# Parameters spread by a small matmul, two loads later, a home of its own for the third w1 piece, and a low part in three pieces, in an attention, routing and MLP kernel

## The chip, the cores and the metric

The kernel runs on one core of one Trainium2 chip. The metric is the time of one execution on the device in microseconds (us), as the median of several runs. A core has five engines with instruction streams of their own: PE (TensorE, matmuls), DVE (VectorE), ACT (ScalarE), POOL (GpSimd) and SP (SyncE, which only issues transfers). They wait for one another through semaphores: `wait_ge(s, n)` holds an engine's stream until the semaphore s has reached n.

## The reference, cut to what matters

```python
# attention: batch 4, heads 8, 768 positions, head size 64
scores = q @ k.T / 8
is_global = pos[None, :] < n_global                # 8
is_local = (rel >= 0) & (rel < n_local)            # 96
scores += -slopes[h] * dist                        # per head
a = softmax(where(is_global | is_local, scores, -1e9))
x = (a @ v) as rows: 3072 tokens x 512

# routing: 8 experts, each takes 384 tokens, greedily by the largest logit
for e in range(8):
    out[mask_e] = relu(x[mask_e] @ w1[e]) @ w2[e]  # 512 -> 1024 -> 512

# dense part over all 3072 rows
h = x @ w_in                                       # 512 -> 2048
out = (max(h, 0) + alpha * min(h, 0)) @ w_out      # 2048 -> 512
```

## The kernel before, in words

**Three stages.** The first stage is attention. It works through 24 tiles of 128 query rows, 8 heads each. Since only 8 global and 96 local keys count, a tile needs one or two blocks of 128 keys. The second stage is a short routing stage for the first expert. The third is a loop of eight trips, one an expert, in which the 384 rows of an expert are gathered, sent through its two weight matrices and straight on through the dense part, and scattered to the output. Every matrix product of the third stage is made as three matmuls, high times high, high times low and low times high: a float32 value is kept as a rounded high part (`hi`, made by ACT) and the rest (`lo`, made by POOL or DVE).

**The start.** SP loads the parameters n_global and n_local to one partition (`none`), then the q and k rows of the first tile, then both parameters again to all 128 partitions (`nraw`, L218 and L219), then v and the gate weights `wg`. DVE turns the one-partition copy into a flag, `windowed`, at L381. Each engine reads the flag and branches: the short body is the general path (any parameters), the `Else` body the windowed path that runs here. On DVE the general path's code stands in the stream between the branch (L397) and the code that runs. In the `Else` body DVE first waits for `nraw`, casts it to `nf` (L373), makes the distance tables from it (L498 to L502) and the bias tables (L505, L508), and copies the transposed keys from PSUM (L474). PE makes the transposes of q and k (L600) and some matmuls that only keep it busy (`keep_warm`, L605), and then the first scores (L621), which wait for the keys that DVE copied. POOL splits the dense weights w_in and w_out into high and low parts (`split`, L274 and L276) in 32 pieces of 128x512; it issues the loads of the first two pieces right after the flag (L283) and makes its first split after `s_const`, which DVE gives at L518.

**A trip** has 24 slots. `h s` is the product that makes hidden block s, and `a s` the product that adds it to the outputs. Slots 0 to 7 belong to the expert and slots 8 to 23 to the dense part. A list, `ORDER`, holds them written out; every engine walks it:

```text
h0 h1 h2 a0 h3 a1 h4 a2 h5 a3 h6 a4 h7 a5 a6 a7 | h8 h9 h10 a8 h11 a9 ... h23 a21 a22 a23
```

Each `h s` of the expert reads one 128-column piece of w1. Its pieces come through two staging buffers, and their high and low parts have two homes (`w1s`, piece c in home c % 2). So ACT makes the high part of piece 2 (`hi_w1`, L966) only after `h0` has read piece 0, and POOL then makes its low part (`split_w1`, L904). At the end of a trip POOL makes the low parts of the next trip's pieces 2 and 3, between the three scatters of the output rows (`store_rows`, L930).

**The dense hidden block** of slot s goes: PE makes it in PSUM, ACT makes two Relu copies (L1003 and L1004, the buffers `g32` and `neg`), DVE joins them (L1281), ACT rounds to the high part (L1007), POOL makes the low part, 128 x 384 (L943), and PE's `a s` reads both in three groups of 128 columns. POOL's low part of slot s also frees a half of `g32` for ACT's Relu copies of slot s + 2.

**Routing for the next expert** runs inside the trip. DVE compares in halves (L1113), PE sums (`sums`, L1327 and L1330) and DVE goes on from the sums. The tables `READY`, `HALF` and `SUMMED` say at which slot each step stands on DVE and on PE. Step 2's comparison stands on DVE at h2 and h3.

Of the kernel before, what the change touches and what calls it, by code (L numbers as in the profile page):

```python
# [18 lines left out]
F32 = mybir.dt.float32  # L19
# [8 lines left out]
P = 128  # L28
# [6 lines left out]
def attention_moe_mlp(nc, q, k, v, n_global, n_local, w_gate, w1, w2, w_in, w_out, alpha, out):  # L35
# [21 lines left out]
    with ExitStack() as top:  # L57
# [14 lines left out]
        with ExitStack() as ctx:  # L72
# [37 lines left out]
            lgp = keyi[:, :].rearrange("p (s h e) -> p s h e", s=2, h=H)  # L110
            wgz = part(DC * 2 * NE).rearrange("p (c x) -> p c x", c=DC)
# [31 lines left out]
            s_one = sem("parameters_for_the_flag_loaded", ctx)  # L143
            s_far = sem("distances_ready", ctx)
# [57 lines left out]
            def _(sp):  # L202
# [15 lines left out]
                sp.dma_start(nraw[:, 0:2], n_global.bitcast(I32).rearrange("(a c) -> a c", a=1).broadcast_to((P, 2))).then_inc(s_par, 16)  # L218
                sp.dma_start(nraw[:, 2:4], n_local.bitcast(I32).rearrange("(a c) -> a c", a=1).broadcast_to((P, 2))).then_inc(s_par, 16)  # L219
# [4 lines left out]
                with sp.If(flag < 1):  # L224
                    with sp.Fori(0, H) as h:
# [13 lines left out]
                with sp.Else():  # L239
# [3 lines left out]
                    load_k(1)  # L243
                    for g in range(TT + 2):
# [17 lines left out]
            def _(pool):  # L262
# [19 lines left out]
                for n in range(2):  # L282
                    pool.dma_start(stage[:, n, :], pieces[n][0]).then_inc(s_stage[n], 16)  # L283
                flag = pool.value_load(windowed[0:1, 0:1], min_val=0, max_val=1)
                with pool.If(flag < 1):
                    for n in range(len(pieces)):
                        split(n)
                with pool.Else():
                    pool.wait_ge(s_const, 1)
                    for n in range(len(pieces)):  # L290
                        split(n)
# [65 lines left out]
            def _(dve):  # L357
# [7 lines left out]

                dve.wait_ge(s_iot, 1)
# [30 lines left out]
                with dve.If(flag < 1):  # L397
# [4 lines left out]
                    dve.wait_ge(s_ldv[0], 16)  # L402
# [55 lines left out]
                with dve.Else():  # L458
# [37 lines left out]
                    parameters()  # L496
# [58 lines left out]
            def _(pe):  # L555
# [41 lines left out]
                with pe.Else():  # L597
# [5 lines left out]
                    def keep_warm(n):  # L603
                        for _ in range(n):
                            pe.matmul(psO[:, 0:P], ident[:], ident[:], start=True, stop=True, skip_group_check=True)  # L605
# [46 lines left out]

                    pe.wait_ge(s_ldq, 16)
# [3 lines left out]
                    keep_warm(5)  # L657
# [43 lines left out]
        with ExitStack() as ctx:  # L701
# [4 lines left out]
            g32 = sbuf("g32", [P, 2, CAP], F32, ctx)  # L706
            neg = sbuf("neg", [P, CAP], F32, ctx)
# [84 lines left out]
            t_gr = sem("dense_hidden_ready", ctx)  # L792
# [663 lines left out]
```

## Time and profile before

| what | value |
| --- | --- |
| median of three runs | 1116.32 us (1115.12 to 1117.23) |
| profiled execution, its own time | 1115.24 us |
| span of the profiled execution | 1113.5 us |
| PE busy | 1071.3 us (96%) |
| DVE, ACT, POOL busy | 604.6, 465.4, 451.7 us |
| TensorE clock, mean granted share | 0.979 |

The span runs from the first instruction of the program to the last. The profiled execution's own time holds the span and what lies around it. Matmuls overlap in the trace: one of 384 columns is drawn 0.33 us long while the next one starts 0.17 us later, so that two starts compared say more than busy time. Times of the trace count from the span's start. "<-" in a waiting row names who ended the idle time; "issue" stands there when the profile shows nobody.

### The profile page before, as it was taken

The numbers are of one execution on the slowest core, as the hardware profiler recorded it, in microseconds if no ns is written. First come the engines' busy times: TensorE is split into PE (matmuls) and PEld (weight loads), VectorE is DVE, ScalarE is ACT, GpSimd is POOL, SyncE is SP. The second block draws the span as 40 slices with busy tenths as digits, with TensorE's granted clock in tenths as the row PEclk, the third lists the DMA queues.
The fourth block names the chain that finished last, engine by engine and source line by source line (L and its number), as shares of the span: only waits on it lengthen the run. The fifth ranks groups of instructions, "written<-read, shape, count | busy, mean of one in ns | idle before, by whom it ended". The sixth has DMA issues, their size and how long they took to land.

```text
span 1113.5 us, 22525 instructions
## 1 busy us (share of the span) xinstructions
PE 1071.3 (96%) x7929; PEld 963.7 (87%) x7929; DVE 604.6 (54%) x1713; ACT 465.4 (42%) x1138; POOL 451.7 (41%) x415
## 2 busy tenths in 40 slices
PE   6999999679999999999999999999999999999997
PEld 5888888569988998898989898989998899889996
DVE  5887877574463646454555456445554555551211
ACT  5877777013334333433343343333433433243332
POOL 3777200036225622562354245424632463156222
PEclk9999999579999999999999999999999999999999
DMA  6788653023011401230222022111301130114000
GB/s 153 210 223 230 168 146 100 12 86 96 1 39 48 122 0 39 73 95 0 60 79 68 2 73 94 38 37 47 102 20 38 47 108 15 38 47 122 2 1 29
DMA packets 132988, 80.98 MB, mean 73 GB/s; under 512 B 83780, under 2 KB 116548, under 8 KB 132932
## 3 DMA queue, kind: packets, MB, share of 16 engines
q1 hardware_dynamic: 126532, 59.29, 19.9%
q0 software_dynamic: 6400, 20.98, 5.8%
q8 instruction: 32, 0.52, 0.2%
q14 instruction: 24, 0.20, 0.1%
HBM read 67.66 MB, written 12.58 MB: 72 GB/s over the span
## 4 chain that ended last, share of the span: by engine, by line
PE 40%; issue 25%; POOL 10%; DVE 4%; ACT 1%; DMA 0%; POOLq 0%; DVEq 0%; ACTq 0%
PE b_bank L1351 13%; PE b_bank L1353 12%; PE b_bank L1352 12%; POOL hT_lo L943 6%; POOL w_lo L908 2%; DVE onehot L1113 2%; POOL w_lo L904 1%; PE b_bank L1327 1%; PE b_bank L1316 1%; PE b_bank L1346 1%; POOL x_gathered L914 1%; DMA x_gathered<-x_rows,idx_next 0%; ACT w_hi L970 0%; DVE onehot L1091 0%; POOLq L942 0%
## 5 line engine op out<-in xcount | busy, mean ns | idle before, releaser
L943 POOL TENSOR_TENSOR hT_lo<-g,hT_hi 128x384 fp32r<-128x384 f32 x128 | 137.6, 1075 | 385.2 <-ACT hT_hi L1007 385.0
L1281 DVE SCALAR_TENSOR_TENSOR g<-neg,minus_slope,g 128x384 f32<-128x384 f32 x128 | 86.1, 673 | 213.9 <-ACT neg L1004 213.0
L1351 PE MATMUL b_bank<-yT_hi,wi_hi 128*128 128x384 f32 x512 | 175.8, 343 | 0.0
L1353 PE MATMUL b_bank<-yT_hi,wi_lo 128*128 128x384 f32 x512 | 172.2, 336 | 0.0
L1352 PE MATMUL b_bank<-yT_lo,wi_hi 128*128 128x384 f32 x512 | 171.6, 335 | 0.0
L1351 PE MATMUL b_bank<-wo_hi,hT_hi 128*128 128x512 f32 x384 | 153.7, 400 | 0.6
L1353 PE MATMUL b_bank<-wo_hi,hT_lo 128*128 128x512 f32 x384 | 151.6, 395 | 0.0
L1352 PE MATMUL b_bank<-wo_lo,hT_hi 128*128 128x512 f32 x384 | 151.2, 394 | 0.0
L1007 ACT ACTIVATE hT_hi<-g 128x384 fp32r<-128x384 f32 x128 | 67.3, 526 | 169.5 <-DVE g L1281 169.5
L1003 ACT ACTIVATE g<-b_bank 128x384 f32<-128x384 f32 x128 | 62.6, 489 | 173.0 <-PE b_bank L1353 161.4
L904 POOL TENSOR_TENSOR w_lo<-w_stage,w_hi 128x512 fp32r<-128x512 f32 x64 | 86.2, 1347 | 77.7 <-ACT w_hi L966 77.2
L908 POOL TENSOR_TENSOR w_lo<-w_stage,w_hi 128x512 fp32r<-128x512 f32 x64 | 96.3, 1505 | 51.5 <-ACT w_hi L970 51.5
L1113 DVE TENSOR_TENSOR onehot<-best,digit_thresholds 128x1536 bf16<-128x1536 f32 (+2 forms) x68 | 111.2, 1651 | 1.2
L315 ACT ACTIVATE arena<-arena 128x256 f32<-128x256 f32 (+1 forms) x192 | 91.7, 481 | 23.3 <-DVE arena L483 20.8
L1351 PEld LDWEIGHTS b_bank<-yT_hi,wi_hi 128*128 128x128 f32 x512 | 96.3, 188 | 3.3
L1352 PEld LDWEIGHTS b_bank<-yT_lo,wi_hi 128*128 128x128 f32 x512 | 96.2, 188 | 2.9
L1277 DVE SCALAR_TENSOR_TENSOR hT_lo<-b_bank,hT_hi 128x384 fp32r<-128x384 f32 x64 | 35.4, 556 | 113.4 <-ACT hT_hi L997 113.4
L1353 PEld LDWEIGHTS b_bank<-yT_hi,wi_lo 128*128 128x128 f32 x512 | 96.1, 188 | 0.0
L1351 PE MATMUL b_bank<-xT_hi,w_hi 128*128 128x384 f32 x256 | 87.1, 340 | 2.1 <-POOL w_lo L904 1.3
L1351 PE MATMUL b_bank<-hT_hi,w_hi 128*128 128x384 f32 x256 | 87.5, 342 | 0.1
L1353 PEld LDWEIGHTS b_bank<-wo_hi,hT_lo 128*128 128x128 f32 x384 | 72.0, 188 | 15.8
L1353 PE MATMUL b_bank<-hT_hi,w_lo 128*128 128x384 f32 x256 | 85.7, 335 | 0.0
(185 smaller groups left out, 2072.6 us busy)
## 6 DMA issues: line engine op xcount, KB each, us to landing
w_stage<-in_moe_w_dram SPq DMA_DIRECT2D x128, 256.0 KB, 3.1
arena<-in_q_dram SPq DMA_DIRECT2D x24, 256.0 KB, 3.2
arena<-in_k_dram SPq DMA_DIRECT2D x24, 256.0 KB, 4.2
arena<-in_v_dram SPq DMA_DIRECT2D x24, 256.0 KB, 3.6
x_rows<-arena SPq DMA_DIRECT2D x24, 256.0 KB, 2.4
stage<-in_moe_w_in_dram POOLq DMA_DIRECT2D x16, 256.0 KB, 4.2
stage<-in_moe_w_out_dram POOLq DMA_DIRECT2D x16, 256.0 KB, 3.9
arena<-in_v_dram SPq DMA_DIRECT2D x16, 32.0 KB, 2.8
```

Source lines behind the costliest of these rows:

```text
L315: act.activation(Sp[:, g % 2, h, at], Sp[:, g % 2, h, at], ACT.Exp, scale=-1.0, bias=nmax[:, g % 2, h:h + 1], accum_out=rsum[:, g % 2, h:h ...
L904: pool.tensor_tensor(w1s[1][:, c % 2], st1[:, c % 2], w1s[0][:, c % 2].bitcast(F32), ALU.subtract).then_inc(t_w1, 1)
L908: pool.tensor_tensor(w2s[1][:, c % 2], st2[:, c % 2], w2s[0][:, c % 2].bitcast(F32), ALU.subtract).then_inc(t_w2, 1)
L943: pool.tensor_tensor(hT[1][:, s % 3, :], g32[:, s % 2, :], hT[0][:, s % 3, :].bitcast(F32), ALU.subtract).then_inc(t_gr, 1)
L1003: act.activation(g32[:, s % 2, :], psH[s % 2][:, 0:CAP], ACT.Relu)
L1007: act.activation(hT[0][:, s % 3, :], g32[:, s % 2, :], ACT.Copy).then_inc(t_gh, 1)
L1113: return dve.tensor_tensor(onehot[:, a:z, 0:n], best[:, a:z].rearrange("p (t a) -> p t a", a=1).broadcast_to((P, z - a, n)), thrs[:, 0:n]. ...
L1277: dve.scalar_tensor_tensor(hT[1][:, s % 3, :], psH[s % 2][:, 0:CAP], 0.0, hT[0][:, s % 3, :].bitcast(F32), ALU.max, ALU.subtract).then_inc ...
L1281: dve.scalar_tensor_tensor(g32[:, s % 2, :], neg[:], minus_slope[:, g:g + 1], g32[:, s % 2, :], ALU.mult, ALU.add).then_inc(t_ga, 1)
L1351: pe.matmul(dst, stat[0], mov[0], start=first, stop=False)
L1352: pe.matmul(dst, stat[0], mov[1], start=False, stop=False)
L1353: return pe.matmul(dst, stat[1], mov[0], start=False, stop=last_)
```

## The change

It has these parts.

1. **Parameters.** DVE fills one row of `OTs` with ones. PE multiplies that row (one row of 128 weights) with the two parameter values on partition 0, so that both land on all 128 partitions in PSUM (semaphore `s_nf`), and DVE copies `nf` from there. The two loads to `nraw` remain in the general path alone.
2. **Order of the loads.** v and `wg` of the first tile are issued after q and k of the second tile. POOL issues the first two weight pieces after `s_const`, where it used to do so ahead of its branch.
3. **keep_warm** at the start has 2 matmuls for 5.
4. **w1.** The third piece has a home of its own, `w1_third`, in the memory of `g32` and `neg`. ACT makes its high part at the end of the trip before, as soon as the last low part of the dense hidden blocks is made; POOL its low part right then; POOL's three scatters follow without a split between them.
5. **First dense low part.** POOL's L943 of slot 8 becomes three instructions of 128 x 128, each with a semaphore step of its own, and `a8` waits for them one by one.
6. **Routing.** PE's sums of step 2 move from behind h4 to behind a2.

```diff
-                sp.dma_start(nraw[:, 0:2], n_global...broadcast_to((P, 2))).then_inc(s_par, 16)
-                sp.dma_start(nraw[:, 2:4], n_local...broadcast_to((P, 2))).then_inc(s_par, 16)
-                load_v(0)
-                sp.dma_start(wg[:], w_gate.rearrange("(c p) e -> p c e", p=P)).then_inc(s_wg, 16)
                 sp.wait_ge(s_flag, 1)
...
                     load_k(1)
+                    load_v(0)
+                    sp.dma_start(wg[:], w_gate.rearrange("(c p) e -> p c e", p=P)).then_inc(s_wg, 16)
...
                 with pool.Else():
                     pool.wait_ge(s_const, 1)
+                    first_pieces()
...
+                dve.memset(one_row, 1.0)
                 dve.wait_ge(s_iot, 1)
...
-                    parameters()
+                    dve.wait_ge(s_nf, 1)
+                    link(dve.tensor_copy(nf[:, 0:2], psT[1][:, 0:2]))
...
+                    pe.matmul(psT[1][:, 0:2], one_row, gate5[0:1, 0:2], start=True, stop=True, skip_group_check=True).then_inc(s_nf, 1)
                     pe.wait_ge(s_ldq, 16)
...
-                    keep_warm(5)
+                    keep_warm(2)
...
+            w1_third = [sbuf(f"w1_third_{n}", [P, DC, P], F32R, ctx) for n in ("hi", "lo")]
...
+            def w1_at(n, c):
+                return w1_third[n][:] if c == 2 else w1s[n][:, c % 2]
...
-            SUMMED = [("a", 22), ("a", 23), ("h", 4), ("h", 5), ("a", 5), ("a", 7), ("h", 11), ("h", 12), ("a", 11), ("a", 12),
+            SUMMED = [("a", 22), ("a", 23), ("a", 2), ("h", 5), ("a", 5), ("a", 7), ("h", 11), ("h", 12), ("a", 11), ("a", 12),
...
+                        if s == FC:
+                            for c in range(CT):
+                                at = slice(c * P, (c + 1) * P)
+                                pool.tensor_tensor(hT[1][:, s % 3, at], g32[:, s % 2, at], hT[0][:, s % 3, at].bitcast(F32), ALU.subtract).then_inc(t_gf if c < CT - 1 else t_gr, 1)
...
                         split_w1(r + 1, 2)
-                        store_rows(r, 0)
+                        for c in (0, 2, 1):
+                            store_rows(r, c)
                         split_w1(r + 1, 3)
-                        store_rows(r, 2)
-                        store_rows(r, 1)
...
+                hi_w1(0, 2)
...
-                        if what == "h" and s < 2:
-                            hi_w1(r, s + 2)
+                        if (what, s) == ("h", 1):
+                            hi_w1(r, 3)
...
+                    if not last:
+                        act.wait_ge(t_gr, 2 + GC * (r + 1))
+                        hi_w1(r + 1, 2)
                     act.wait_ge(t_free, r + 1)
...
-                        pe.wait_ge(t_gr, 2 + GC * r + s - FC + 1)
                         for c in range(CT):
+                            if s == FC and c < CT - 1:
+                                pe.wait_ge(t_gf, (CT - 1) * r + c + 1)
+                            elif s == FC or c == 0:
+                                pe.wait_ge(t_gr, 2 + GC * r + s - FC + 1)
```

The start of SP's stream, where the first loads are issued (`none` holds the parameters on one partition, `arena` q, k and v), before:

```order
L208 DMA arena<-in_q_dram 128x8x64
L211 DMA arena<-in_k_dram 128x8x64
L218 DMA nraw<-in_n_global_dram 128x2
L219 DMA nraw<-in_n_local_dram 128x2
L214 DMA arena<-in_v_dram 128x8x64
L221 DMA wg<-in_moe_w_gate_dram 128x4x8
L223 TENSOR_LOAD windowed [waits path_flag_ready]
...
L208 DMA arena<-in_q_dram 128x8x64 [waits q_transposed]
L211 DMA arena<-in_k_dram 128x8x64 [waits k_transposed]
```

The same place of SP's stream in the change:

```order
L210 DMA arena<-in_q_dram 128x8x64
L213 DMA arena<-in_k_dram 128x8x64
L221 TENSOR_LOAD windowed [waits path_flag_ready]
...
L210 DMA arena<-in_q_dram 128x8x64 [waits q_transposed]
L213 DMA arena<-in_k_dram 128x8x64 [waits k_transposed]
L216 DMA arena<-in_v_dram 128x8x64
L246 DMA wg<-in_moe_w_gate_dram 128x4x8
```

Only q and k are now issued ahead of the flag; `nraw` is gone from the path that runs, and v and `wg` stand behind the second q and k.

The end of a trip on POOL, from the last dense low part on (`w_lo` with L904 is a w1 piece, with L908 a w2 piece; `out_dram` is the scatter), before:

```order
L943 TENSOR_TENSOR hT_lo<-g,hT_hi 128x384 [waits dense_hidden_hi_ready]
L908 TENSOR_TENSOR w_lo<-w_stage,w_hi 128x512 [waits w2_hi_ready]
L903 REGISTER_ALU [waits tokens_of_this_expert_kept]
L904 TENSOR_TENSOR w_lo<-w_stage,w_hi 128x512 [waits w1_hi_ready]
L928 ISA
L930 DMA out_dram<-x_gathered,idx_now 3072x512 [waits out_rows_ready_scalar]
L903 REGISTER_ALU
L904 TENSOR_TENSOR w_lo<-w_stage,w_hi 128x512 [waits w1_hi_ready]
L928 REGISTER_ALU
L930 DMA out_dram<-x_gathered,idx_now 3072x512 [waits out_rows_ready_scalar]
L930 DMA out_dram<-x_gathered,idx_now 3072x512 [waits out_rows_ready_vector]
```

The same place on POOL in the change:

```order
L965 TENSOR_TENSOR hT_lo<-g,hT_hi 128x384 [waits dense_hidden_hi_ready]
L925 TENSOR_TENSOR w_lo<-w_stage,w_hi 128x512 [waits w2_hi_ready]
L920 REGISTER_ALU [waits tokens_of_this_expert_kept]
L921 TENSOR_TENSOR w_third_lo<-w_stage,w_third_hi 128x512 [waits w1_hi_ready]
L945 ISA
L947 DMA out_dram<-x_gathered,idx_now 3072x512 [waits out_rows_ready_scalar]
L945 REGISTER_ALU
L947 DMA out_dram<-x_gathered,idx_now 3072x512 [waits out_rows_ready_scalar]
L947 DMA out_dram<-x_gathered,idx_now 3072x512 [waits out_rows_ready_vector]
L920 REGISTER_ALU
L921 TENSOR_TENSOR w_lo<-w_stage,w_hi 128x512 [waits w1_hi_ready]
```

The third piece's low part stands where it stood, now in a tile of its own, and the fourth piece's has moved behind all three scatters.

PE's sums of step 2, with the last matmul of h4 (`xT_hi`) ahead of them and the first of a2 (`hT_hi`) behind, before:

```order
L1351 MATMUL b_bank<-xT_hi,w_hi 128x384
L1352 MATMUL b_bank<-xT_lo,w_hi 128x384
L1353 MATMUL b_bank<-xT_hi,w_lo 128x384
L1323 ISA
L1327 MATMUL b_bank<-is_best,onehot 128x8 [waits router_operand_ready]
L1327 MATMUL b_bank<-is_best,onehot 128x8 x23
L1351 MATMUL b_bank<-hT_hi,w_hi 128x384 [waits w2_ready,hidden_ready]
```

The same sums on PE in the change:

```order
L1376 MATMUL b_bank<-hT_hi,w_hi 128x384
L1377 MATMUL b_bank<-hT_lo,w_hi 128x384
L1378 MATMUL b_bank<-hT_hi,w_lo 128x384
L1348 ISA
L1352 MATMUL b_bank<-is_best,onehot 128x8 [waits router_operand_ready]
L1352 MATMUL b_bank<-is_best,onehot 128x8 x23
L1376 MATMUL b_bank<-xT_hi,w_hi 128x384 [waits hidden_ready,w1_ready]
```

They now stand between the last matmul of a2 and the first of h5, one product (a2) later.

## Rows read from the trace of the kernel before

**Rows 1.** The page, its part on busy time: engine, busy us, share, instructions.

```profile
PE 1071.3 (96%) x7929; PEld 963.7 (87%) x7929; DVE 604.6 (54%) x1713; ACT 465.4 (42%) x1138; POOL 451.7 (41%) x415
```

**Rows 2.** The timeline, first 18 us: start, length, engine, line, operation, idle before.

```profile
3.16 0.14 DVE L381 CAST windowed<-gate 1x1 int32<-1x1 f32 x1
...
4.78 2.04 PE L600 MATMUL a_bank<-ident,arena 128*128 128x128 f32 x8 [4.78 <-DMA arena<-in_q_dram]
...
9.78 0.17 DVE L373 CAST nf<-nraw 128x2 f32<-128x2 int32 x1 [6.48 <-issue]
...
12.91 2.08 PE L621 MATMUL a_bank<-arena 64*128 64x128 f32 x16 [3.96 <-DVE arena L474]
...
17.56 0.61 POOL L274 CAST wi_hi<-stage 128x512 fp32r<-128x512 f32 x1 [12.62 <-DVE arena L518]
```

**Rows 3.** The second load of `nraw` alone: length in ns, start, time to landing.

```profile
L219 SPq DMA_DIRECT2D nraw<-in_n_local_dram x1: 432/432/432, 3.5 to 3.5; - x1
...
DMA to landing us min/median/max: 4.3/4.3/4.3
```

**Rows 4.** Stretches: from:to, us, busy by engine, PEclk, DMA share, GB/s.

```profile
6.00:9.00 3.00, 2.95 (x14) 2.65 (x12) 0.00 (x0) 0.53 (x1) 0.00 (x0) 1.00 0.87 246
...
12.00:15.00 3.00, 2.09 (x17) 1.90 (x18) 2.27 (x14) 2.03 (x9) 0.00 (x0) 0.59 0.16 35
```

**Rows 5.** The timeline after attention: POOL's first work since the weight splits.

```profile
201.90 0.14 POOL L892 IOTA iota_e<- 128x8 f32 x1 [80.10 <-POOLq L72]
```

**Rows 6.** Waits over the whole span: us in total, times, longest us.

```profile
PEld b_bank L1351 <- POOL hT_lo L943: 2.6, 7, 0.4
...
PE b_bank L1351 <- POOL w_lo L904: 1.3, 7, 0.2
...
PE b_bank L1327 <- DVE onehot L1113: 0.9, 4, 0.3
```

**Rows 7.** The timeline of PE where h1 ends and h2 begins, third trip.

```profile
468.73 0.33 PE L1352 MATMUL b_bank<-xT_lo,w_hi 128*128 128x384 f32 x1
468.90 0.34 PE L1353 MATMUL b_bank<-xT_hi,w_lo 128*128 128x384 f32 x1
469.42 0.44 PE L1351 MATMUL b_bank<-xT_hi,w_hi 128*128 128x384 f32 x1 [0.18 <-POOL w_lo L904]
469.70 0.34 PE L1352 MATMUL b_bank<-xT_lo,w_hi 128*128 128x384 f32 x1
```

**Rows 8.** The timeline of DVE, ACT and POOL around the same place.

```profile
461.53 1.00 POOL L943 TENSOR_TENSOR hT_lo<-g,hT_hi 128x384 fp32r<-128x384 f32 x1 [2.84 <-ACT hT_hi L1007]
...
462.49 1.29 POOL L908 TENSOR_TENSOR w_lo<-w_stage,w_hi 128x512 fp32r<-128x512 f32 x1
...
463.58 0.60 ACT L1021 ACTIVATE x_gathered<-b_bank 128x512 f32<-128x512 f32 x1 [1.65 <-PE b_bank L1353]
...
468.34 0.56 DVE L1277 SCALAR_TENSOR_TENSOR hT_lo<-b_bank,hT_hi 128x384 fp32r<-128x384 f32 x1 [3.37 <-ACT hT_hi L997]
```

**Rows 9.** The timeline of PE around the sums of step 2, third trip.

```profile
479.76 0.34 PE L1353 MATMUL b_bank<-xT_hi,w_lo 128*128 128x384 f32 x1
480.28 0.76 PE L1327 MATMUL b_bank<-is_best,onehot 128*128 128x8 bf16 x24 [0.18 <-DVE onehot L1113]
```

**Rows 10.** The timeline of PE at the first matmuls of a8, third trip.

```profile
506.79 0.34 PE L1353 MATMUL b_bank<-yT_hi,wi_lo 128*128 128x384 f32 x1
507.19 0.50 PE L1351 MATMUL b_bank<-wo_hi,hT_hi 128*128 128x512 f32 x1
507.53 0.39 PE L1352 MATMUL b_bank<-wo_lo,hT_hi 128*128 128x512 f32 x1
507.76 0.40 PE L1353 MATMUL b_bank<-wo_hi,hT_lo 128*128 128x512 f32 x1
```

**Rows 11.** The timeline of POOL and ACT at the same place.

```profile
506.12 1.02 POOL L943 TENSOR_TENSOR hT_lo<-g,hT_hi 128x384 fp32r<-128x384 f32 x1 [8.22 <-ACT hT_hi L1007]
...
508.08 0.47 ACT L1003 ACTIVATE g<-b_bank 128x384 f32<-128x384 f32 x1
```

More of the change, by code:

```diff
@@ L224, in _ @@
                 with sp.If(flag < 1):
+                    sp.dma_start(nraw[:, 0:2], n_global.bitcast(I32).rearrange("(a c) -> a c", a=1).broadcast_to((P, 2))).then_inc(s_par, 16)
+                    sp.dma_start(nraw[:, 2:4], n_local.bitcast(I32).rearrange("(a c) -> a c", a=1).broadcast_to((P, 2))).then_inc(s_par, 16)
+                    sp.dma_start(wg[:], w_gate.rearrange("(c p) e -> p c e", p=P)).then_inc(s_wg, 16)
                     with sp.Fori(0, H) as h:
@@ L281, in _, with first_pieces @@
                 pool.wait_ge(s_flag, 1)
-                for n in range(2):
-                    pool.dma_start(stage[:, n, :], pieces[n][0]).then_inc(s_stage[n], 16)
+                def first_pieces():
+                    for n in range(2):
+                        pool.dma_start(stage[:, n, :], pieces[n][0]).then_inc(s_stage[n], 16)
                 flag = pool.value_load(windowed[0:1, 0:1], min_val=0, max_val=1)
                 with pool.If(flag < 1):
+                    first_pieces()
                     for n in range(len(pieces)):
@@ L289, in _ @@
                     pool.wait_ge(s_const, 1)
+                    first_pieces()
                     for n in range(len(pieces)):
@@ L604, in keep_warm @@
                         for _ in range(n):
-                            pe.matmul(psO[:, 0:P], ident[:], ident[:], start=True, stop=True, skip_group_check=True)
+                            pe.matmul(psO[:, P:2 * P], ident[:], ident[:], start=True, stop=True, skip_group_check=True)
                     def scores(g):
@@ L705, in attention_moe_mlp @@
             hT = [sbuf(f"hT_{n}", [P, 3, CAP], F32R, ctx) for n in ("hi", "lo")]
-            g32 = sbuf("g32", [P, 2, CAP], F32, ctx)
-            neg = sbuf("neg", [P, CAP], F32, ctx)
+            with ExitStack() as dense:
+                g32 = sbuf("g32", [P, 2, CAP], F32, dense)
+                neg = sbuf("neg", [P, CAP], F32, dense)
+            w1_third = [sbuf(f"w1_third_{n}", [P, DC, P], F32R, ctx) for n in ("hi", "lo")]
+            sbuf("rest_of_dense", [P, 3 * CAP - 2 * DC * P], F32, ctx)
             st1 = sbuf("w1_stage", [P, 2, DC, P], F32, ctx)
@@ L792, in attention_moe_mlp @@
             t_gr = sem("dense_hidden_ready", ctx)
+            t_gf = sem("first_dense_hidden_part_ready", ctx)
             t_y = sem("hidden_used", ctx)
@@ L965, in hi_w1 @@
                     act.wait_ge(t_ld1[c % 2], 16 * (FC // 2 * r + c // 2 + 1))
-                    act.activation(w1s[0][:, c % 2], st1[:, c % 2], ACT.Copy).then_inc(t_w1h, 1)
+                    act.activation(w1_at(0, c), st1[:, c % 2], ACT.Copy).then_inc(t_w1h, 1)
                 def hi_w2(r, c):
@@ L1363, in hidden @@
                         if s < FC:
-                            stat = [w[:, s % 2, d, :] for w in w1s]
+                            stat = [w1_at(n, s)[:, d, :] for n in range(2)]
                             mov = [x[:, d, :] for x in xT]
```

11 lines of the change are left out of this document (6 added, 5 removed).

## The prediction

> **What bounds the kernel now.** I read the page first. PE is busy for 96% of the span [rows 1], so outside the start an edit helps only where it takes away time in which PE stands still. Next come the waits over the whole span [rows 6]. Three kinds of PE wait belong to the lines that change: on POOL's low part of a w1 piece (7 times), on DVE's comparison (4 times) and, on PE's weight loads, on POOL's dense low part (7 times). All are short. Last comes the timeline of the first 18 us [rows 2], where PE stands still longest: 3.96 us ahead of the first scores at 12.91, released by DVE's copy of the keys. The reader is to see there that this copy stands in DVE's stream behind the tables, that the tables stand behind the cast of `nf`, and that the cast starts only at 9.78, after 6.48 us of idle time. From the cast to the first scores it is 12.91 - 9.78 = 3.13 us. What bounds the start is the moment at which DVE gets going again.
>
> **What holds DVE until 9.78.** The second `nraw` load is issued at 3.5 and lands 4.3 us later, at 7.8 [rows 3]. DVE goes on 2.0 us after that, and the profile names nobody as the releaser ("issue") [rows 2]. So the parameters were there, and something else came last. DVE has just branched over the whole body of the general path. I take it that the code behind the branch is loaded by a transfer of its own, and that this transfer shares the transfer engines with the loads issued around it: at 6 to 9 us they are busy for 0.87 of the time and move 246 GB/s [rows 4].
>
> The Trainium skill states such a rule (Runtime: NRT & Kernel Launch, section on instruction fetch mechanics): sequential prefetch breaks at a taken branch whose target is outside the two pages held, and the engine waits for a DMA to bring the page. The 2.0 us agree with it and don't prove it. By that rule the small matmul alone would win nothing, since the code would still come at 9.7; the first term below would be 0 unless the emptier queues bring the code earlier.
>
> **Part 1 and 2, the start.** The flag is written at 3.16 + 0.14 = 3.30. PE's first transpose waits for q and starts at 4.78 [rows 2], so by then PE has read the flag and taken its branch. The new matmul stands ahead of it and runs at 4.8 at the latest. It has two columns and one row of weights. No row shows that form: from below it costs 0, from above a transpose, 2.04 / 8 = 0.26 us a pass, in two passes 0.5 us; I take 0.3, which delays q's transposes by as much, and that is hidden, since PE waits 3.96 us for DVE later. So `nf` can be copied from about 5.1 on. That is one end: the cast moves from 9.78 to 5.1, 4.7 us. The other end is a code load that comes no sooner than now: 0 us. Between them I use what else is in the queues. Before, two `nraw` loads, v, `wg` and two weight pieces of POOL follow q and k. Now nothing follows them until the second q. PE has transposed both q and k by 4.78 + 2.04 = 6.8, so they are through before that. I put the code's arrival at 6.4 and the cast at 6.5. Gain: 9.78 - 6.5 = 3.3 us.
>
> Does something else become last? The second q and k are issued when PE has transposed the first ones, as before. They have to be there when the first scores end, at 6.5 + 3.13 + 2.08 = 11.7, some 4.5 us after their issue near 7; with a landing time like that in [rows 3], 4.3, this just fits; if they are late, 0.3 us are lost. v is read only by the first product with v. `wg` is read at L517, ahead of `s_const`, 7.8 us behind the cast, so near 14.2, over 5 us after its issue. The weight pieces are moved past PE's start and behind `s_const`: POOL's first cast now is at 17.56, directly behind it [rows 2]; it would be 3.3 us earlier and then wait some 4.3 us for its pieces, near 18.6. All 32 pieces slide by 1.0 us. That is hidden: POOL is idle for 80.1 us between the splits and its next work at 201.90 [rows 5]. Without that cover it would cost the 1.0 us.
>
> **Part 3, two keep_warm matmuls for five.** At 12 to 15 us the granted clock is 0.59 in the mean, so mostly at the lower of its two levels, after PE stood idle from about 9 on; ahead of it, with PE busy for 2.95 of 3 us, it is 1.00 [rows 4]. The first scores take 2.08 us [rows 2]; at the full clock they would take no less than 2.08 x 0.59 = 1.2 us. In the change PE would be idle from about 7.8 to 9.6, less than half as long, though it has done less before. If the clock holds, up to 0.9 us are won, about half of it ahead of DVE's first read; if the clock falls earlier instead, up to 0.5 us are lost. I take +0.4.
>
> **Part 4, w1's third piece.** Matmuls of 384 columns start 0.17 us apart; h2's first starts 469.42 - 468.90 = 0.52 us behind h1's last and the second one another 0.28 behind that [rows 7]. That is 0.35 us of wait and up to 0.11 for the restart, 7 times [rows 6]: 2.5 to 3.2 us, I take 2.8. Where does the wait go? The last dense low part ends at 461.53 + 1.00 = 462.53, ACT has nothing to do until 463.58 and the rounding takes some 0.6, POOL is free at 462.49 + 1.29 = 463.78 and needs another 1.29 [rows 8]. So the piece is ready near 465.1, four us ahead of h2. The next thing that h2 waits for is h0's low part by DVE, which ends at 468.34 + 0.56 = 468.90 [rows 8]; h2 would start at 468.90 + 0.17 = 469.07. It fits by 0.17, and ACT's Relu ahead of it comes sooner, since ACT rounds no piece in front of it any more. The three scatters and the fourth piece only change places on POOL.
>
> **Part 5, three low parts.** a8's first matmul comes 507.19 - 506.79 = 0.40 us behind h10's last, 0.23 over the usual distance, and the next one 0.34 behind it for a usual 507.76 - 507.53 = 0.23 [rows 10]. That is 0.23 to 0.34 us, 7 times [rows 6]; I take 0.28, so 2.0 us. On POOL 384 columns take 1.02 and 512 take 1.29 [rows 8, 11], 0.27 for 128 more, so a piece of 128 costs about 1.02 - 2 x 0.27 = 0.5 us. The first is ready at 506.12 + 0.5 = 506.6, ahead of 506.96, where PE could start. The third is ready at 507.6; PE reads it after six matmuls, at 506.96 + 6 x 0.23 = 508.3. ACT's Relu copy of slot 10, which waits for the third, starts at 508.08 now [rows 11]. So the 0.5 us more on POOL lie beside PE's work.
>
> **Part 6, sums of step 2.** They start 480.28 - 479.76 = 0.52 us behind h4's last matmul instead of 0.17 [rows 9]: 0.35 us. Of the 4 such waits [rows 6] one is in the routing stage, so 3 x 0.35 = 1.0 us. Behind a2, about 2 us later, the comparison is long done. DVE's next step waits for these sums, and PE asks for it only behind h5, another 2 us on; DVE's low part of h5 comes when h5 ends, so what is queued behind the wait is not late.
>
> **The sum.** 3.3 + 0.4 + 2.8 + 2.0 + 1.0 = 9.5 us. The profiled execution's own time becomes 1115.24 - 9.5 = 1105.7. The median lies 1.08 above that execution's time, which gives 1116.32 - 9.5 = 1106.8.
>
> **The rivals.**
> - *The code comes no sooner* (0.14). For: 2.0 us without a releaser. Against: full queues at that time. The start gives 0 and the trips 5.8: 1110.5.
> - *No code load, DVE waits for the parameters alone* (0.10). Then the cast is at 5.1 and the start gives 4.7 + 0.4: 1116.32 - 10.9 = 1105.4. Against it: the 2.0 us.
> - *The waits in the trips only change their releaser* (0.06). h2 has 0.17 us of slack to DVE's low part. If parts 4 and 6 give nothing, 1110.6; with the start alone, 1112.6.
> - *The three low parts turn it round* (0.03). If a piece of 128 columns cost POOL as much as one of 384, 1.02, the third would be ready at 506.12 + 3.06 = 509.2 for 508.3, and ACT's Relu would wait 1.1 us for it; a8 would lose 0.9 where it should win 0.28, in 8 trips 7 us, and with the Relu's delay handed on to slot 10's low part over 9: 1116.5 and more, slower than before. It decides from about 1.1 us a piece on. Against it: the slope between 384 and 512 columns.
>
> The forecast itself has 0.67. **How the numbers follow.** Below, all terms at their best give 4.7 + 0.9 + 3.2 + 2.4 + 1.0 = 12.2 us, 1104.1, and I leave 0.6 for the scatter of a median. Above, the code rival with the trips at their least, 4.9 us, gives 1111.4; I stop at 1111.0. A measurement of this kernel can't tell less than about 0.2%, 2.2 us, from no change. Every case but the last lies further below 1116.32 than that: faster 0.95, same 0.03, slower 0.02.
>
> **What would show it.** In the timeline `nf` is copied near 6.5 (5.1: no code load; 9.7: unchanged), and the first scores follow 3.1 us later; the granted clock at the first scores is 1.00. h2's, a8's and step 2's first matmuls come 0.17 us behind the one ahead of them, and their three rows are gone from the waits. POOL's three low parts of 128 columns take 0.5 us each. I am wrong if attention, though it starts sooner, ends no sooner, if h2 has DVE as its new releaser, or if POOL's or ACT's dense work shows a new wait in each trip.

## The result and the profile after

| | before | after |
| --- | --- | --- |
| median, same chip | 1116.78 us (1115.12 to 1117.99, 4 runs) | 1107.85 us (1107.10 to 1109.01, 4 runs) |
| ratio | | 0.9922 [0.9905, 0.9939] |
| profiled execution, own time | 1115.24 us | 1109.01 us |
| its span, and mean granted share | 1113.5 us, 0.979 | 1107.2 us, 0.981 |

The change is 8.9 us faster, 0.78%. The two profiled executions are only 6.2 us apart, and that of after is the slowest of its four runs. Why is part of what follows.

The page of after, busy time by engine:

```profile
PE 1068.6 (97%) x7925; PEld 965.4 (87%) x7925; DVE 588.3 (53%) x1714; ACT 465.5 (42%) x1138; POOL 465.3 (42%) x431
```

Against [rows 1] DVE is busy for 16.3 us less and POOL for 13.6 us more, although the only new instructions of weight are POOL's 16 more low parts, some 5 us. The prediction had nothing of this; its reason comes with e9.

**The start.** The timeline of after, its first 24 us:

```profile
4.65 0.58 PE L661 MATMUL a_bank<-gate,arena 1*128 1x2 f32 x2 [4.65 <-issue]
5.16 1.97 PE L608 MATMUL a_bank<-ident,arena 128*128 128x128 f32 x8
...
7.42 0.16 DVE L504 COPY nf<-a_bank 128x2 f32<-128x2 f32 x1 [4.10 <-issue]
...
10.53 2.08 PE L629 MATMUL a_bank<-arena 64*128 64x128 f32 x16 [2.54 <-DVE arena L481]
...
15.34 3.79 PE L629 MATMUL a_bank<-arena 64*128 64x256 f32 x16 [0.83 <-issue]
...
20.53 0.61 POOL L277 CAST wi_hi<-stage 128x512 fp32r<-128x512 f32 x1 [3.38 <-DMA stage<-in_moe_w_in_dram]
```

`nf` comes at 7.42 for 9.78 [rows 2], and the first scores 3.11 us behind it, as before. So 2.4 us are won there. But `nf`'s source is in PSUM at 4.65 + 0.58 = 5.23: DVE stands still for another 2.2 us with nobody named. And the scores of the second tile, 64x256, take 3.79 us for the 2.00 us of the same form in before:

```profile
17.32 2.00 PE L621 MATMUL a_bank<-arena 64*128 64x256 f32 x16 [0.83 <-ACT arena L310]
```

The row is of the timeline of before. 3.79 is nearly twice as long. e1 below takes 3.79 us for the same form in a stretch with a granted clock of 0.50, the lower of TensorE's two clocks, so I read these 3.79 us as the lower clock too. The column of the granted clock in after doesn't say so. Two of its stretches (columns as in [rows 4]) show 1.00, while the durations in them are those of half the speed:

```profile
12.00:15.00 3.00, 2.51 (x14) 1.89 (x12) 2.16 (x17) 2.57 (x12) 0.00 (x0) 1.00 0.04 10
15.00:18.00 3.00, 2.66 (x12) 2.40 (x14) 0.93 (x6) 1.21 (x7) 1.32 (x2) 1.00 1.11 237
```

The first tile's `logits` are the place where this can be summed. They start at 31.2 before and 30.9 after, 21.4 and 23.5 us behind `nf`. Of the 2.4 us 2.1 are gone again by then in this execution, and the slower scores are what differs.

**The trips.** PE at h1 and h2 in after, second trip, to be read beside [rows 7]:

```profile
360.50 0.33 PE L1378 MATMUL b_bank<-xT_hi,w_lo 128*128 128x384 f32 x1
360.67 0.33 PE L1376 MATMUL b_bank<-xT_hi,w_third_hi 128*128 128x384 f32 x1
360.85 0.33 PE L1377 MATMUL b_bank<-xT_lo,w_third_hi 128*128 128x384 f32 x1
```

h2 starts 0.17 us behind h1's last and the next one 0.18 behind that, for 0.52 and 0.28: 0.45 us gone. POOL and ACT at the end of the same trip [rows 8]:

```profile
353.10 1.02 POOL L965 TENSOR_TENSOR hT_lo<-g,hT_hi 128x384 fp32r<-128x384 f32 x1 [2.85 <-ACT hT_hi L1029]
354.08 1.29 POOL L925 TENSOR_TENSOR w_lo<-w_stage,w_hi 128x512 fp32r<-128x512 f32 x1
355.32 1.29 POOL L921 TENSOR_TENSOR w_third_lo<-w_stage,w_third_hi 128x512 fp32r<-128x512 f32 x1
356.78 1.03 POOL L947 DMA_INDIRECT out_dram<-x_gathered,idx_now  x1 [0.16 <-issue]
```

The third piece is whole at 355.32 + 1.29 = 356.6, four us ahead of h2. At a8 [rows 10] PE and POOL show:

```profile
396.89 1.65 POOL L963 TENSOR_TENSOR hT_lo<-g,hT_hi 128x128 fp32r<-128x128 f32 x3 [8.20 <-ACT hT_hi L1029]
...
397.57 0.33 PE L1378 MATMUL b_bank<-yT_hi,wi_lo 128*128 128x384 f32 x1
397.74 0.39 PE L1376 MATMUL b_bank<-wo_hi,hT_hi 128*128 128x512 f32 x1
397.97 0.40 PE L1377 MATMUL b_bank<-wo_lo,hT_hi 128*128 128x512 f32 x1
```

a8 follows at 0.17 for 0.40, its second matmul at the usual 0.23 for 0.34. The sums of step 2 [rows 9]:

```profile
372.98 0.34 PE L1378 MATMUL b_bank<-hT_hi,w_lo 128*128 128x384 f32 x1
373.16 0.76 PE L1352 MATMUL b_bank<-is_best,onehot 128*128 128x8 bf16 x24
```

Inside the trips the three kinds of wait of [rows 6] are gone; of the sums' waits the routing stage's one remains. Ahead of the first trip PE now waits 0.8 us once for the third piece's low part, where it waited 0.9 us for DVE's `xT_lo`, so nothing changes there. Four rows of after's waits, the second and third of them new:

```profile
POOL iota_e L909 <- POOLq L72: 78.7, 1, 78.7
ACT w_third_hi L987 <- POOL hT_lo L965: 5.0, 7, 0.7
...
PE b_bank L1376 <- POOL w_third_lo L921: 0.8, 1, 0.8
...
PE b_bank L1352 <- DVE onehot L1138: 0.3, 1, 0.3
```

ACT's new wait costs nothing, since nothing else was for it to do. POOL's idle time of 78.7 us, 80.10 before [rows 5], is the cover for its later splits.

To measure the trips apart from the start, I take the copy of `idx_now`, which DVE makes once a trip; its line in the trace of before (times, length in ns, first and last start):

```profile
L1269 DVE COPY idx_now<-idx_next x8: 157/157/159, 285.5 to 1039.7; 128x3 int32<-128x3 int32 x8
```

The same line in after:

```profile
L1294 DVE COPY idx_now<-idx_next x8: 157/158/159, 285.6 to 1033.5; 128x3 int32<-128x3 int32 x8
```

From the first copy to the end of the span it is 1113.5 - 285.5 = 828.0 us before and 1107.2 - 285.6 = 821.6 after: 6.4 us, called *the trips' gain* below. The forecast had 5.8. The rows above add up to it: h2 wins 0.45 us in 7 trips, 3.2; a8 wins 0.23 + 0.11 = 0.34 in 7, 2.4; the sums 0.35 in 3, 1.0; together 6.6.

### The profile page after: what moved, and what is told of

Its sections match the earlier page's. It is cut to its first block, busy times and chain, and to the rows that moved or that the text cites. A ratio compares the mean times of both kernels' runs of the same rounds, so it can differ in the third digit from the quotient of the medians.

```text
span 1107.2 us, 22545 instructions
## 1 busy us (share of the span) xinstructions
PE 1068.6 (97%) x7925; PEld 965.4 (87%) x7925; DVE 588.3 (53%) x1714; ACT 465.5 (42%) x1138; POOL 465.3 (42%) x431
## 4 chain that ended last, share of the span: by engine, by line
PE 56%; issue 15%; POOL 7%; DVE 2%; POOLq 0%; ACT 0%; DVEq 0%
PE b_bank L1376 18%; PE b_bank L1378 17%; PE b_bank L1377 17%; POOL hT_lo L965 4%; PE b_bank L1352 1%; POOL w_lo L925 1%; POOL w_lo L921 1%; POOL x_gathered L931 1%; PE b_bank L1341 1%; PE b_bank L1371 0%; POOL hT_lo L963 0%; DVE onehot L1138 0%; DVE onehot L1116 0%; PE b_bank L1329 0%; ACT w_hi L991 0%
## 5 line engine op out<-in xcount | busy, mean ns | idle before, releaser
L965 POOL TENSOR_TENSOR hT_lo<-g,hT_hi 128x384 fp32r<-128x384 f32 x120 | 131.3, 1094 | 311.5 <-ACT hT_hi L1029 311.4
L322 ACT ACTIVATE arena<-arena 128x256 f32<-128x256 f32 (+1 forms) x192 | 91.7, 481 | 24.5 <-DVE arena L490 21.9
L1138 DVE TENSOR_TENSOR onehot<-best,digit_thresholds 128x1536 bf16<-128x1536 f32 (+2 forms) x68 | 95.8, 1424 | 1.2
L1377 PE MATMUL b_bank<-hT_lo,w_hi 128*128 128x384 f32 x256 | 85.6, 334 | 0.0
```

The source lines that it names most:

```text
L322: act.activation(Sp[:, g % 2, h, at], Sp[:, g % 2, h, at], ACT.Exp, scale=-1.0, bias=nmax[:, g % 2, h:h + 1], accum_out=rsum[:, g % 2, h:h ...
L965: pool.tensor_tensor(hT[1][:, s % 3, :], g32[:, s % 2, :], hT[0][:, s % 3, :].bitcast(F32), ALU.subtract).then_inc(t_gr, 1)
L1138: return dve.tensor_tensor(onehot[:, a:z, 0:n], best[:, a:z].rearrange("p (t a) -> p t a", a=1).broadcast_to((P, z - a, n)), thrs[:, 0:n]. ...
L1377: pe.matmul(dst, stat[0], mov[1], start=False, stop=False)
```

## The experiments

Each was timed against the kernel before on its own chip (e1 to e4 on one, e5 to e8 on the next, e9 to e12 on the third); the medians of before there were 1118.73, 1117.40 and 1118.46 us in the three groups. "Trips' gain" is 828.0 less the same difference of the kernel's own trace. The lower clock is read from the first tile's `logits` less `nf`: some 21 to 22 us without a long stretch at the lower clock, 23 to 24 with one.

| kernel | median us | ratio | `nf` at | to `logits` | trips' gain |
| --- | --- | --- | --- | --- | --- |
| e1, trips alone | 1111.37 | 0.9938 [0.9919, 0.9957] | 9.8 | 24.3 | 6.4 |
| e2, start alone | 1115.06 | 0.9971 [0.9959, 0.9982] | 7.5 | 23.3 | -0.3 |
| e3, keep_warm(5) | 1105.99 | 0.9895 [0.9874, 0.9916] | 7.5 | 21.7 | 6.3 |
| e4, keep_warm(7) | 1107.09 | 0.9903 [0.9883, 0.9924] | 7.2 | 21.1 | 6.4 |
| e5, the change again | 1107.47 | 0.9910 [0.9894, 0.9927] | 7.5 | 21.1 | 6.3 |
| e6, old order of loads | 1111.77 | 0.9945 [0.9931, 0.9959] | 10.0 | 24.2 | 6.4 |
| e7, code next to branch | 1107.39 | 0.9909 [0.9888, 0.9930] | 5.3 | 20.7 | 6.5 |
| e8, e7 and keep_warm(4) | 1107.47 | 0.9912 [0.9896, 0.9928] | 5.3 | 21.9 | 6.3 |
| e9, part 4 alone | 1112.49 | 0.9944 [0.9927, 0.9961] | 10.3 | 21.7 | 4.2 |
| e10, part 5 alone | 1115.24 | 0.9969 [0.9957, 0.9981] | 10.3 | 23.7 | 1.9 |
| e11, part 6 alone | 1116.42 | 0.9984 [0.9971, 0.9998] | 10.2 | 23.9 | 1.1 |
| e12, POOL's pieces early | 1109.66 | 0.9917 [0.9898, 0.9937] | 8.1 | 23.9 | 6.3 |

### Trips alone, start alone

e1 is the kernel before with parts 4, 5 and 6; e2 is the changed kernel without them.

Of e1's difference to before, and then of e2's:

```diff
-                        if what == "h" and s < 2:
-                            hi_w1(r, s + 2)
+                        if (what, s) == ("h", 1):
+                            hi_w1(r, 3)
```

```diff
-                    parameters()
+                    dve.wait_ge(s_nf, 1)
+                    link(dve.tensor_copy(nf[:, 0:2], psT[1][:, 0:2]))
...
-                    keep_warm(5)
+                    keep_warm(2)
```

> The kernel before with parts 4, 5 and 6 alone: w1's third home, the three low parts, the later sums. The start is as before. Theory A (the whole win lies in the trips, the start's is lost to a lower TensorE clock in attention): in the changed kernel a trip takes 107.0 us where it took 107.9, so this kernel wins about 6.8 us, 1110, and is within 2 us of the changed kernel, whose profiled execution won 6.2. Theory B (start and trips both win, as the prediction had it, 3.7 and 5.8): it wins 5.8 and stays 3 us or more above the changed kernel.

> The kernel before with parts 1, 2 and 3 alone: the start. Theory A: the cast of nf comes near 7.4 and the first scores near 10.5, 2.4 us sooner than before, but the scores of the second tile take 3.8 us instead of 2.0 as in the changed kernel, and the sooner start is gone by the end of attention: 0 to 1 us won. Theory B: 2.4 to 3.7 us won.

The medians are 7.4 and 3.7 us below before, so each half gives a gain without the other. Together that is 11.1, more than the 8.9 or 9.9 of the whole change; with intervals of some 2 us on e1 and 1.3 on e2 this is no contradiction. It is theory B of the two. What A had right is e2's second tile, whose scores take 3.78 us. e1's trace is also the first sign that the stretch at the lower clock isn't the change's doing: it has the old start and five keep_warm matmuls, and in it the stretch is long, here with the granted clock on record, in the stretches of e1's trace:

```profile
12.00:15.00 3.00, 2.04 (x17) 1.84 (x17) 2.26 (x14) 2.02 (x9) 0.00 (x0) 0.50 0.09 18
15.00:18.00 3.00, 2.17 (x12) 1.80 (x12) 2.08 (x15) 2.83 (x14) 0.00 (x0) 0.50 0.25 59
18.00:21.00 3.00, 3.00 (x16) 2.48 (x16) 1.00 (x5) 1.17 (x7) 2.62 (x4) 0.50 0.91 206
```

The second tile's scores lie in the second and third of them, with the 3.79 us of after:

```profile
17.77 3.79 PE L621 MATMUL a_bank<-arena 64*128 64x256 f32 x16 [0.83 <-issue]
```

Before, the second of these stretches shows 0.84 and the third 1.00.

### More keep_warm, and the change once more

e3, with e4 alike but for 7 in the place of 5; e5 has no edit:

```diff
-                    keep_warm(2)
+                    keep_warm(5)
```

> The changed kernel with five keep_warm matmuls at the start instead of two. PE is then busy until about 9.3 of the 10.5 us at which the first scores start, instead of 8.0. Theory A (PE has done too little and its clock is taken down from about 10 to 20 us): with the clock kept the second tile's scores take 2.0 us, attention ends 1.5 to 2.5 us sooner and the kernel is that much faster, 1105.5 to 1106.5. Rival C (the clock falls at a set place whatever PE does, or the loss has another cause, such as later weight pieces): same as the changed kernel, within 0.5 us.

> The changed kernel with seven keep_warm matmuls, so that PE is busy until about 10.2, just before the first scores. Theory A: as with five or better by up to 0.5 us; the stretch with 3.8 us scores is gone. Rival C: no difference from the changed kernel; if the matmuls hold the first scores up, 0.2 us slower.

> The changed kernel once more, unedited, so that the others of this call have it on the same chip. About 8 to 9 us below the kernel before. If the spell of low clock in attention comes and goes between executions, the profile may show it at another length than the 3.8 us scores of the first profile.

Five matmuls leave the first scores at 2.08 us. With seven the wait ahead of them is down to 0.16 us and they run at full speed, in e4's timeline:

```profile
10.29 1.16 PE L629 MATMUL a_bank<-arena 64*128 64x128 f32 x16 [0.16 <-DVE arena L481]
```

e5, the changed kernel itself, has them at the lower clock, but those of the second tile at the full one:

```profile
10.63 2.08 PE L629 MATMUL a_bank<-arena 64*128 64x128 f32 x16 [2.65 <-DVE arena L481]
15.10 2.00 PE L629 MATMUL a_bank<-arena 64*128 64x256 f32 x16 [0.83 <-ACT arena L317]
```

So the same kernel has a short stretch in one execution (e5, span 1105.0) and a long one in another (after, span 1107.2), and its price is the 23.5 - 21.1 = 2.4 us between the two. That can be why the profiled pair shows 6.2 and the medians 8.9: before was profiled with a short stretch and after with a long one.

One thing does go with the kernel. In e4, e7 and e8, where PE stands idle for 0.4 us or less ahead of the first scores, these take 1.16, 1.65 and 1.16 us, and the second tile's 2.00. In the eleven other executions PE stands idle for 1.36 us or more there, the first scores take 2.08 us in all of them, and the long stretch follows in seven. Three executions of three kernels are too few to call a closed gap the cure for the long stretch.

The intervals of e3, e4 and e5 overlap, so more keep_warm isn't shown to win time. e3's median lies where theory A had it, but e4, with the gap closed, is no better.

### The order of the loads, and where the code stands

e6 keeps the small matmul and issues every transfer as before, `nraw` among them though nobody reads it on the path that runs. e12 puts back POOL's two pieces alone. e7 leaves all transfers and places the windowed body on DVE first, so that the general path's code no longer lies between branch and body; e8 adds two keep_warm matmuls to it.

Of e6 (e12 has of it the two lines on POOL's pieces), and then of e7:

```diff
+                sp.dma_start(nraw[:, 0:2], ...).then_inc(s_par, 16)
+                sp.dma_start(nraw[:, 2:4], ...).then_inc(s_par, 16)
+                load_v(0)
+                sp.dma_start(wg[:], ...).then_inc(s_wg, 16)
...
+                for n in range(2):
+                    pool.dma_start(stage[:, n, :], pieces[n][0]).then_inc(s_stage[n], 16)
```

```diff
-                with dve.If(flag < 1):
-                    parameters()
+                with dve.If(flag > 0):
...
+                with dve.Else():
+                    parameters()
```

> The changed kernel with its transfers in the old order: both nraw loads (now read by nobody), v, wg and POOL's first two weight pieces go out where they did before; nf still comes from the small matmul. Theory D (DVE waits for its code behind the branch, and the transfers around it hold that code up): nf is copied at 9.5 to 9.9 though the matmul is done at 5.2, the first scores start near 12.9, and the kernel loses 2 us against the changed one. Rival E (DVE had waited for the nraw loads, and the order of the transfers is all the same): nf at 7.4, same time as the changed kernel.

> The changed kernel with DVE's two bodies exchanged in its stream: the windowed path stands directly behind the branch, the general one behind it. Theory D: the code is there, nf is copied as soon as the matmul has landed, 5.3 to 5.6 instead of 7.4, and the first scores start near 8.5; about 2 us won, if the clock keeps up. Rival E (the wait is for the matmul or for something else than code): nf stays at 7.4 and the time is the same.

> As the kernel with DVE's bodies exchanged, with four keep_warm matmuls instead of two, so that PE is busy up to the first scores near 8.5. If code and clock are the two causes, this is the fastest: attention ends 3 to 4.5 us sooner than in the changed kernel with a low spell, 1103 to 1105. If either is not a cause, it is within 1 us of the changed kernel.

> The changed kernel with POOL's first two weight pieces loaded right after the flag again, all other transfers as changed. In the profiles so far attention takes 167.7 to 168.3 us from the first to the last tile's logits with these loads early, and 168.2 to 170.1 with them late. Theory F (the later splits cost attention some 0.9 us): here 168.0 to 168.4, the first split near 14.5 to 15, and if DVE's code still comes at 7.4 the kernel is 0.9 us faster than the changed one. Rival G (these two loads are what holds the code up): nf at 9 or later and the kernel 1 to 2 us slower. Rival H (the spread is chance): 168.2 to 170 again.

In e6 the matmul has long delivered when DVE copies `nf`, and the copy is no sooner than before: the small matmul alone wins nothing. In e7 the copy comes as soon as the matmul is done. The timeline of e6:

```profile
4.65 0.58 PE L657 MATMUL a_bank<-gate,arena 1*128 1x2 f32 x2 [4.65 <-issue]
...
9.96 0.16 DVE L500 COPY nf<-a_bank 128x2 f32<-128x2 f32 x1 [6.64 <-issue]
```

The copy of `nf` in e7:

```profile
L444 DVE COPY nf<-a_bank x1: 159/159/159, 5.3 to 5.3; 128x2 f32<-128x2 f32 x1
```

So what holds DVE is neither the parameters nor the matmul. It is the distance of the branch, 7.4 for 5.3 with the same transfers, and the transfers around it, 10.0 for 7.4 with the same code. e12 lies between with 8.1. The stretches of 6 to 9 us say how full the queues are (the share is the last but one column). In e6:

```profile
6.00:9.00 3.00, 1.98 (x10) 1.69 (x8) 0.00 (x0) 0.60 (x1) 0.00 (x0) 1.00 0.83 241
```

In e12:

```profile
6.00:9.00 3.00, 1.99 (x10) 1.70 (x8) 0.88 (x5) 0.60 (x1) 0.00 (x0) 1.00 0.73 186
```

In after:

```profile
6.00:9.00 3.00, 1.99 (x10) 1.69 (x8) 1.48 (x6) 0.60 (x1) 0.00 (x0) 1.00 0.47 108
```

Shares of 0.83, 0.73 and 0.47 go with `nf` at 10.0, 8.1 and 7.4. On one chip e6's median is 4.3 us above e5's, and their intervals don't meet, so the order of the loads is worth time. It is more than the 2.5 us that `nf` is later and than the 2 us expected; e6's profiled execution also had the long stretch, and where the rest lies is open. The Trainium skill (Runtime: NRT & Kernel Launch, Instruction fetch mechanics) has the engine wait for a DMA when a taken branch's target is outside the pages held. By that rule the adjacent body costs nothing, and the trace of e7 agrees with it.

e7 and e8 bring `nf` 2.1 us sooner than after, and first copies of `idx_now` at 281.8 and 282.3 for e5's 283.3. Their medians, 1107.39 and 1107.47, are level with e5's 1107.47, and e8 missed the 1103 to 1105 that it should have had if code and clock were the two causes of what is left. With intervals of 2 us either way a gain of 1 to 1.5 can't be seen there; whether it is real is open. A part of it is taken back in the profiled executions: PE waits 0.36 us in e7 and 0.88 in e8 for the second tile's k, in e7's timeline:

```profile
10.98 0.66 PE L609 MATMUL a_bank<-ident,arena 128*128 128x128 f32 x4 [0.36 <-DMA arena<-in_k_dram]
```

In after this wait isn't there.

e12 speaks against theory F: from the first to the last tile's `logits` it takes 168.9 us (32.0 to 200.9), with early splits, for 169.0 in after and 169.5 in e5 with late ones. Rival G holds in part, as `nf` comes 0.6 us later.

### The three parts of the trip one by one

e9, e10 and e11 are the kernel before with part 4, 5 or 6 alone.

Of e9, e10 and e11 in this order:

```diff
-                        if what == "h" and s < 2:
-                            hi_w1(r, s + 2)
+                        if (what, s) == ("h", 1):
+                            hi_w1(r, 3)
```

```diff
+                        if s == FC:
+                            for c in range(CT):
```

```diff
-            SUMMED = [("a", 22), ("a", 23), ("h", 4), ...
+            SUMMED = [("a", 22), ("a", 23), ("a", 2), ...
```

> The kernel before with part 4 alone: w1's third home and the new order at the end of a trip. If the wait and the restart behind it both go (0.35 + 0.11 us), a trip gets 0.46 us shorter, so 107.3 us where no sums wait and 107.7 where they do, before 107.8 and 108.2; in all 3.2 to 3.6 us. If only the wait goes and the restart stays, 0.35 a trip, 2.5 us. If the rival is right that the wait only changes its releaser, below 0.1 a trip.

> The kernel before with part 5 alone: the first dense low part in three pieces. With the restart 0.34 us a trip, so trips of 107.4 to 107.5 and 107.8; 2.4 to 2.7 us in all. Without it 0.23 a trip. If POOL's three pieces were dear (1.1 us each), trips get longer instead.

> The kernel before with part 6 alone: step 2's sums behind a2. The trips of 108.2 us become like the others, 107.8; those of 107.8 stay. Some 1.0 us in all, which the timing can't tell from nothing but the lengths of the trips in the profile can. Rival: the wait comes back at the sums of step 3 behind h5, and the trips keep their 108.2.

The trips' gains are 4.2, 1.9 and 1.1 us, 7.2 in all, where the three together give 6.4. Two things lie in this. The 1.0 of the sums' waits is in e9's figure and in e11's. And e10's execution had four such waits for the three of before, 0.35 us each, so that part 5 is worth 2.2 rather than 1.9. Then 4.2 + 2.2 is the 6.4 of all three. e2's -0.3 is of the same kind: four waits in its trips. The waits of e9 show the first: the sums of step 2 (`onehot`, L1123 there) have no wait left in the trips, only the routing stage's, though in e9 they still stand behind h4.

```profile
PE b_bank L1337 <- DVE onehot L1123: 0.7, 1, 0.7
```

DVE's comparison explains it. The timeline of before, third trip, DVE and POOL while the two halves run:

```profile
472.19 1.76 DVE L1113 TENSOR_TENSOR onehot<-best,digit_thresholds 128x1536 bf16<-128x1536 f32 x1
474.33 5.89 DVE L1113 TENSOR_TENSOR onehot<-best,digit_thresholds 128x1536 bf16<-128x1536 f32 x1
474.82 1.29 POOL L904 TENSOR_TENSOR w_lo<-w_stage,w_hi 128x512 fp32r<-128x512 f32 x1
476.06 1.29 POOL L908 TENSOR_TENSOR w_lo<-w_stage,w_hi 128x512 fp32r<-128x512 f32 x1
477.31 1.29 POOL L904 TENSOR_TENSOR w_lo<-w_stage,w_hi 128x512 fp32r<-128x512 f32 x1
```

The same place in after, second trip:

```profile
364.12 2.55 POOL L921 TENSOR_TENSOR w_lo<-w_stage,w_hi 128x512 fp32r<-128x512 f32 x1 [1.15 <-ACT w_hi L987]
...
365.90 2.38 DVE L1138 TENSOR_TENSOR onehot<-best,digit_thresholds 128x1536 bf16<-128x1536 f32 x1
366.63 2.80 POOL L925 TENSOR_TENSOR w_lo<-w_stage,w_hi 128x512 fp32r<-128x512 f32 x1
```

Two halves of one form take 1.76 and 5.89 us before: the second is held while POOL works off three low parts in a row. In after it takes 2.38, and now POOL's are drawn out, 2.55 and 2.80 for 1.29.

In the trips of before the second half takes 4.6 or 5.9 us from the second trip on, 5.9 in three of them, and three is also the number of the sums' waits in the trips; e10 has four of 5.9 and four waits (counted in the weight loads' rows and by the distance of the sums from the matmul ahead of them); e2 the same; e11 three of 5.9 and none, its sums standing a product later; after, e1 and e9 have 2.38 in every trip.

The lengths differ by 5.89 - 4.65 = 1.24 us, one POOL instruction: where it is 4.65, POOL's third low part isn't directly behind the second. Part 4 delays POOL's fourth piece and what follows it, and so it frees DVE; with that the sums are in time wherever they stand. This is also DVE's 16.3 us less on the page: six comparisons that took 3 x 5.89 + 3 x 4.65 = 31.6 us take 6 x 2.38 = 14.3, 17.3 less. Of POOL's 13.6 more, the weight pieces make 10.1 (from 182.5 to 192.6 us in all) and the dense low parts 6.9 (137.6 to 144.5); its other rows are shorter.

The Trainium skill (SBUF — State Buffer, Who interferes with whom) describes a pair of ports that DVE and GpSimd share under an exclusive lock; a DVE instruction with two inputs in SBUF contends for it with a GpSimd instruction that reads SBUF. The rows agree that the two hold each other up. Which of them goes first they don't settle: DVE's record starts at 474.33, 0.49 us ahead of POOL's first of the three, and yet it is DVE's that is long. That the ports are the reason is argued from these rows; a run that moves POOL's work alone, with no other change, was not made.

## Why the prediction was right, and where not

The median, 1107.85 us, lies 1.05 above the forecast of 1106.8 and within the range. The step by step account:

- **The code load (3.3 us forecast, 2.4 measured).** The mechanism held, and both rivals to it fell: "the code comes no sooner" since `nf` moved from 9.78 to 7.42, "no code load, the matmul alone" since e7 and e6 move `nf` with the matmul in place. The size was off: I put the arrival at 6.4, and DVE goes on at 7.42. Neither end was wrong, the choice between them was 0.9 us too good. I had put the code's arrival at 6.4 because q and k are through before 6.8; that says when the queues are empty, and no row gave the time of the code's own transfer.
- **The clock (+0.4 forecast).** This step was wrong. The first scores took 2.08 us as before, not less, and "granted clock 1.00" came true only as a printed figure. What two keep_warm matmuls lack can't be read from the difference of two executions: the long stretch at the lower clock came or stayed away in executions of one kernel (after and e5), for 2.4 us, and in kernels with two and with five of them. I had read one execution of before as the state of the kernel.
- **Part 4 (2.8 us forecast, 4.2 measured).** h2's wait went with its restart: 0.45 us a trip, 3.2 over seven, the upper bound. The other 1.0 comes from the sums' wait, which part 4 takes away through POOL and DVE. That road was not in the working: I had written that "the three scatters and the fourth piece only change places on POOL".
- **Part 5 (2.0 forecast, 2.2 measured).** e10's own figure is 1.9 with one sums' wait more than before had. The rows of a8 give the upper bound, 0.34 us a trip: here too the restart went with the wait. The three pieces take 0.46 us each in the median, for 0.5 forecast, and 1.65 together where the one low part took 1.02; nobody waits for them. The rival "three low parts turn it round" fell.
- **Part 6 (1.0 forecast).** Alone it gives 1.1 (e11), on top of part 4 it gives nothing: after part 4 there is no wait to take away. The sum 2.8 + 2.0 + 1.0 = 5.8 came near the 6.4 in part by luck: one term was too small for the reason that another was too large.
- **The waits only change their releaser.** This rival fell too: 0.17 us to DVE's low part was enough.
- **POOL's splits.** The first cast was forecast near 18.6 and came at 20.53; the pieces are issued at 15.83, where I had put `s_const` near 14.3, and take 4.6 us to land. The slide is hidden all the same, as [rows 5] promised: 78.7 us of idle time remain. e12, with a first cast at 16.21, has a ratio of 0.9917, no other than that of after.
- **The new matmul** takes 0.58 us in two passes and puts PE's transposes at 5.16 for 4.78, 0.4 us for 0.3, unseen by anyone.

Start 2.4 and trips 6.4 are 8.8 us; the medians show 8.9, and 9.9 on e5's chip. The forecast was 9.5, with 0.9 too much for the code load, 0.4 for a clock that gave nothing, and 0.6 too little in the trips. That the total is off by only 0.7 is luck in part, as these errors partly cancel.

## What to carry to other kernels

An idle stretch behind a branch that the profile puts down to nobody is worth a test by itself: put the body next to the branch, or keep the transfers around it few. Before two edits are summed, look whether one of them removes the other's wait, and read what an instruction's own length hides: a DVE instruction that takes 5.9 us for 1.8 is a wait that no row of waits shows. One profiled execution is one draw of the clock at the start; compare `logits` less `nf`, or the like, before a difference of two us is called an effect.

## What the runs showed of the hardware that I had not expected

- DVE stood still behind the branch for 4.10 us with the queues at 0.47 (to 7.42), and for 6.64 us at 0.83 (to 9.96), the same code both times.
- The length of the low-clock stretch at the start varies for one kernel: second tile's scores 3.79 us in after, 2.00 in e5. By the first tile's `logits` it was long in seven of the fourteen profiled executions told here (after, e1, e2, e6, e10, e11, e12) and short or absent in the other seven, with old and new start alike. All seven had PE idle for over 2.5 us ahead of the first scores.
- The granted clock's column reads 1.00 for the first stretches of some traces while matmuls of one form take 3.79 for 2.00 us. The durations decide.
- A comparison of 128x1536 on DVE took 1.76, 2.38, 4.65 or 5.89 us, by what POOL did beside it.
